# Attention's output: one half copied by ScalarE, the other added by VectorE straight from PSUM

### Which function is being tuned?

```python
# attention, B, H, S, D = 4, 8, 1152, 64
q_pool = q.reshape(B, H, S // 2, 2, D).mean(axis=3)
scores = np.matmul(q_pool, k.transpose(0, 1, 3, 2)) / np.sqrt(D)
scores = scores - np.max(scores, axis=-1, keepdims=True)
attn = np.exp(scores)
attn = attn / (np.sum(attn, axis=-1, keepdims=True) + 1e-09)
x = np.matmul(attn, v)                 # then to (B * S/2, H * D) = (2304, 512)
# two layers, w_in 512 x 2048, w_out 2048 x 512
h = x @ w_in;  x = (h * np.cos(h)) @ w_out
h = x @ w2_in; y = np.where(h > 0.0, h, np.exp(np.minimum(h, 0.0)) - 1.0) @ w2_out
```

### Which lines change?

ScalarE copies only the half of `o_ps` that lies on the other partitions. VectorE reads the half on its own partitions from `o_ps` itself when it adds the two. So the matmuls of the next group now wait for the addition and not for the copy. The addition is issued behind the slot's first subtraction and the reciprocal; before, it stood behind the third subtraction.

```diff
-            o_parts = sb("o_parts", [P, 2, NV])
+            o_parts = sb("o_parts", [P, NV])
...
-                        at_least(pe, o_copied, group)
+                        at_least(pe, o_added, group)
...
-                    nc.scalar.activation(o_parts[own, 0, :], o_ps[own, 0:NV], ACT.Copy)
-                    nc.scalar.activation(o_parts[own, 1, :], o_ps[other, 0:NV], ACT.Copy)\
+                    nc.scalar.activation(o_parts[own, :], o_ps[other, 0:NV], ACT.Copy)\
                         .then_inc(o_copied, 1)
...
                     nc.vector.tensor_tensor(x_flat[own, bass.ds(p * SQ + half * NV, NV)],
-                                            o_parts[own, 0, :], o_parts[own, 1, :], ALU.add)\
+                                            o_ps[own, 0:NV], o_parts[own, :], ALU.add)\
                         .then_inc(o_added, 1)
...
                         if k == 0 and exists(pair, "p"):
                             inverse(pair, tile)
-                    for group in ended(p, i - 1):
-                        add_parts(*group)
+                        if k == 0:
+                            for group in ended(p, i - 1):
+                                add_parts(*group)
```

### What does the profiler show before the change?

The page is one execution under the profiler, slowest core; times in us unless marked ns, Lnnn a source line. Parts: engine busy times, 40 slices in busy tenths (PEclk is TensorE's granted clock), DMA queues, the critical chain, the costliest instruction groups (busy, mean ns, idle before and its releaser), DMA issues.

```text
span 1397.9 us, 26075 instructions
## 1 busy us (share of the span) xinstructions
PE 1345.6 (96%) x8336; PEld 1275.7 (91%) x8336; DVE 964.2 (69%) x2004; ACT 806.3 (58%) x1665; POOL 583.7 (42%) x594
## 2 busy tenths in 40 slices
PE   6999999999999998799999999999999999999998
PEld 5999999999999997789999999998899999999997
DVE  5888888888888886798676777789534343433433
ACT  6989999899998896555343444455423232222322
POOL 5777777777777763672111111157311111111110
PEclk9999999999999999999999999999999999999999
DMA  3111111112111110330000000033000000000000
GB/s 119 52 51 51 51 51 53 57 51 58 52 51 51 51 47 1 106 98 23 1 0 0 0 0 0 0 91 109 28 1 23 1 23 0 23 0 23 0 23 23
DMA packets 52329, 50.34 MB, mean 36 GB/s; under 512 B 2880, under 2 KB 37696, under 8 KB 52288
## 3 DMA queue, kind: packets, MB, share of 16 engines
q1 hardware_dynamic: 52288, 49.82, 12.6%
HBM read 45.09 MB, written 4.72 MB: 36 GB/s over the span
## 4 chain that ended last, share of the span: by engine, by line
PE 49%; DVE 8%; POOL 1%; issue 1%; ACT 0%; POOLq 0%; DVEq 0%
PE y_ps L843 25%; PE h_ps L820 25%; DVE act_out L1011 3%; DVE act_out L1018 2%; POOL arg L793 1%; DVE act_out L1004 1%; DVE arg L993 1%; DVE act_out L1026 1%; ACT w_in_hi L955 0%; DVE x_lo L986 0%; POOL w_out_lo L778 0%; ACT L914 0%; DVE g_lo L1036 0%; POOL w_in_lo L778 0%; DVE stage L886 0%
## 5 line engine op out<-in xcount | busy, mean ns | idle before, releaser
L820 PE MATMUL h_ps<-x_hi,w_in_hi 128*128 128x384 f32 x768 | 259.1, 337 | 5.0 <-DVE x_lo L986 5.0
L820 PE MATMUL h_ps<-x_hi,w_in_lo 128*128 128x384 f32 x768 | 258.9, 337 | 0.0
L820 PE MATMUL h_ps<-x_lo,w_in_hi 128*128 128x384 f32 x768 | 258.4, 337 | 0.0
L367 POOL TENSOR_SCALAR probs<-probs,exp_inv 128x1152 f32<-128x1152 f32 x144 | 178.1, 1237 | 159.9 <-DVE exp_inv L561 159.9
L928 ACT ACTIVATE g_hi<-act_out 128x384 fp32r<-128x384 f32 x192 | 100.8, 525 | 245.4 <-DVE act_out L1026 204.8
L569 DVE TENSOR_SCALAR_CACHE_REDUCE probs<-score_ps 128x1152 f32<-128x1152 f32 x144 | 195.5, 1358 | 61.0 <-PE score_ps L398 57.8
L578 DVE TENSOR_TENSOR probs_lo<-ring_ps,probs_hi 128x384 fp32r<-128x384 f32 x432 | 223.3, 549 | 13.5 <-ACT probs_hi L479 10.7
L998 DVE TENSOR_SCALAR arg<-h_ps 128x384 f32<-128x384 f32 x96 | 53.5, 558 | 235.8 <-PE h_ps L820 235.8
L479 ACT ACTIVATE probs_hi<-ring_ps 128x384 fp32r<-128x384 f32 x432 | 192.2, 501 | 34.6 <-PE ring_ps L412 31.9
L412 PE MATMUL ring_ps<-ident,probs 128*128 128x128 f32 x1296 | 189.0, 280 | 13.5 <-POOL probs L367 10.1
L398 PE MATMUL score_ps<-k_t,q_t 128*128 128x384 f32 x960 | 193.2, 339 | 2.6 <-DVE probs L569 1.9
(11 more groups left out here) (69 smaller groups left out, 2747.1 us busy)
## 6 DMA issues: line engine op xcount, KB each, us to landing
k_raw<-in_k_dram SPq DMA_DIRECT2D x32, 288.0 KB, 2.8
q_raw<-in_q_dram SPq DMA_DIRECT2D x16, 576.0 KB, 4.4
v_raw<-in_v_dram SPq DMA_DIRECT2D x32, 288.0 KB, 2.8
stage<-in_moe_w_in_dram SPq DMA_DIRECT2D x32, 256.0 KB, 3.0
stage<-in_moe_w_out_dram SPq DMA_DIRECT2D x32, 256.0 KB, 2.6
out_dram<-stage SPq DMA_DIRECT2D x12, 192.0 KB, 2.1
out_dram<-stage SPq DMA_DIRECT2D x12, 128.0 KB, 2.3
out_dram<-stage SPq DMA_DIRECT2D x12, 64.0 KB, 1.8
```

Of the source, the lines that this page charges most:

```text
L367: nc.gpsimd.tensor_scalar(probs[:, r, :], probs[:, r, :], exp_inv[:, r:r + 1], 1.0, ALU.mult, ALU.mult).then_inc(probs_made, 1)
L820: last = nc.tensor.matmul(h_ps[:, j % HR, 0:TB], w_in[w][:, c, j * P:(j + 1) * P], x_split[x][:, c, :], start=(i == 0), stop=(i == len(ste ...
```

### What were the times without the change?

| what | before |
|---|---|
| time, median of 2 runs | 1,401.19 us (1,401.08 to 1,401.31) |
| span of the profiled execution | 1,397.9 us |
| TensorE (PE) busy over the span | 1,345.6 us, 96% |
| VectorE (DVE) | 964.2 us, 69% |
| ScalarE (ACT) | 806.3 us, 58% |
| GpSimd (POOL) | 583.7 us, 42% |

### What was predicted before the run?

TensorE was taken to bound the attention; stalls of 5.2 us in each of 16 pairs gave 83 us, less 5 us of swallowed idle time and some for the end pairs: 79 us slower, 1,480 us, 8 in 10 between 1,458 and 1,498.

### Faster or slower?

New time over old: 1.0524, so slower.

The kernel after takes 1,474.6 us (median of 2 runs, 1,472.2 to 1,477.0), against 1,401.2 us before: a ratio of 1.0524, with an interval of 1.0483 to 1.0565. That is 73.4 us slower. The profiled executions differ by 77.3 us, 1,475.2 against 1,397.9; the one after is the slower of its two runs, which explains why this is more than 73.4.

The account below looks back on a forecast made before the run.

Parts of the forecast that it names:

- TensorE bounds the attention: In the attention, the first 530 us or so: TensorE, busy 98.1 of 100 us, sets the pace; its waits move the end.
- The saved copy on ScalarE: In each of 64 attention groups: ScalarE loses one 406 ns copy, which is off the path.
- Four stalls per pair: Before weighted matmuls in four slots: TensorE waits 1.4, 1.2, 1.6 and 1.0 us for the addition, 5.2 us per pair.
- that of slot 1: Slot 1 of each pair: weighted matmuls at 317.39, addition over at about 318.6, so TensorE waits 1.2 us.
- VectorE can't use a stall to get ahead: In the attention slots: VectorE's next drain waits for scores behind the stalled matmuls; no separate size given.
- Small idle times swallowed: Before transposes in the attention: stalls swallow TensorE's small idle times, 5 us taken off in all.
- The sum: Over the attention: 5.2 us in 16 pairs, 83 us, less 5 us and some for first and last pairs: 79 us.
- forecast's own strongest objection: Attention: slack in TensorE's busy time makes up the later start, time stays about 1,402 us; within 2% had chance 0.05.

### Why was the prediction right?

**The main cause.** The only PSUM bank for the output is given back by VectorE's addition, where ScalarE's copy had done it, and the addition stands behind a 1.36 us drain, a guarded sum, a 0.55 us subtraction and a reciprocal in VectorE's order. TensorE, the pacing engine, waits for it 63 times, 66.2 us in all by the profile. Shown by the runs: with the addition moved alone the kernel took 1,398.6 us; with TensorE's wait changed on top, and no other line, 1,477.9 us. So the changed wait by itself costs 79 us, no less than the whole change (73.4 us, 1,474.6 against 1,401.2).

**TensorE bounds the attention.** Forecast: whatever makes TensorE wait there moves the end. It held: one of the 16 pairs of heads took 33.54 us before and 38.40 after, and 16 times 4.86 us is 77.8 us, against 77.3 us between the profiled spans. The attention is a little longer than the 530 us that the forecast gave it: its last copy starts at 557 us. The saved copy on ScalarE, 406 ns in each of 64 groups, bought nothing that the runs can tell, as forecast: with both copies kept and the same wait the kernel took 1,477.9 us, and a pair 38.43.

**Four stalls per pair.** A pair runs in nine slots, and in four of them (8, 1, 3 and 5) TensorE begins a new group of output. Forecast: it is held there for 1.4, 1.2, 1.6 and 1.0 us, together 5.2 us. That came from the place of VectorE's reciprocal in the rows before, with the addition put behind it. Measured from the moment when the scores are ready: 1.36, 1.02, 1.68 and 0.99 us, together 5.05. Three of four were within 0.1 us. The mis-sized term is that of slot 1, 0.18 us too long. The addition accounts for 0.10 us of it: it was put to end 0.65 us after the reciprocal's start, and TensorE went on 0.55 us after it. The reciprocal itself began 1.81 us after the drain, and not 1.88 as in the row before.

**VectorE can't use a stall to get ahead.** Forecast: its next drain waits for scores that stand behind the stalled matmuls. It held: its idle time before its drains of the scores rose from 57.8 to 162.9 us over the span.

**Small idle times swallowed.** Forecast: 5 us off for TensorE's small idle times before transposes, since a stall would hide them. Measured: the four stalls come to 5.05 us and the pair grew by 4.86, so 0.19 us was made up in a pair, 3 us in 16. TensorE's waits for GpSimd's probabilities fell from 10.1 to 9.4 us, and those of its weight loads from 11.8 to 5.3 us. So there was some swallowing, less than was taken off.

**The sum.** 16 times 5.2 us is 83 us, and 5 us off, with some more off for the first and last pairs, is 78 us or less; the forecast wrote 79, so its sum doesn't quite close. The 79 us stand against 77.3 us between the profiled spans and 73.4 us between the timed medians. Part of this closeness is luck: the stalls were put 0.15 us per pair too long, 2.4 us in all, and the swallowing 2 us too large, and the two nearly cancel.

**What fell.** The forecast's own strongest objection was that slack hidden in TensorE's busy time would make up for the later start and leave the time at about 1,402 us. Only 0.19 of 5.05 us per pair was made up. Two other explanations fell as well. One is that VectorE's read of PSUM costs: without that read, and with the same wait, the kernel took 1,477.9 us. The other is that moving the addition ahead of two subtractions costs: that alone gave 1,398.6 us. The place does decide the price of the wait: with the addition first in its slot the kernel of the change took 1,421.3 us, with it last 1,577.6 us.

### What carries over to other kernels?

When an instruction that frees a buffer for the bounding engine moves to another engine, price it by that engine's program order: everything that stands ahead of it in the slot is added to the time of release, however short the instruction is. Here saving a copy of 0.41 us put a release behind 1.9 us of other work (the drain's start at 311.33 to the addition's at 313.21). With one buffer and no second to turn to, the consumer that frees it belongs on the engine that gets to it first, and putting it first on the other engine is no free remedy if what it then delays (here the drain of the scores) feeds the bounding engine too: it still cost 20 us here. A second bank for the output was not tried.

### What did the runs show of the hardware?

**After some stalls of about 2 us TensorE comes back at half clock.** Stalls of 0.9 to 1.4 us left the granted clock where it was: 1.00 from 200 to 500 us of the change. With the addition put last in its slot (one run) nearly all stalls were 1.9 to 2.3 us, and the granted clock of 100 us stretches was between 0.91 and 0.95, with single microseconds at 0.50 behind a stall. The clock fell behind 27 of 63 stalls, and each of these cost 1.4 to 1.5 us on top of the stall. Stalls of 2.3 us are found on both sides. That kernel took 103 us more than the change: 64 us are longer waits, and some 39 us the lower clock.

**The same addition took 707 ns in one place of the slot and 443 in another.** In the kernel before it reads two SBUF tiles, and by form it reads

```profile
L587 DVE TENSOR_TENSOR x_t<-o_parts 64x288 f32 x56 | 39.6, 707 | 0.9
```

With the addition moved behind the first subtraction and the same two SBUF tiles, the row is

```profile
L587 DVE TENSOR_TENSOR x_t<-o_parts 64x288 f32 x56 | 24.8, 443 | 0.9
```

A slot of the kernel before has the addition under way together with two instructions of GpSimd:

```profile
310.88 1.25 POOL L367 TENSOR_SCALAR probs<-probs,exp_inv 128x1152 f32<-128x1152 f32 x1 [0.87 <-DVE exp_inv L561]
311.51 0.92 DVE L587 TENSOR_TENSOR x_t<-o_parts 64x288 f32 x1
312.09 1.62 POOL L334 TENSOR_TENSOR v_split<-v_raw,v_split 128x576 fp32r<-128x576 f32 x1
```

and the same slot with the addition moved:

```profile
311.77 0.43 DVE L587 TENSOR_TENSOR x_t<-o_parts 64x288 f32 x1
312.06 1.25 POOL L367 TENSOR_SCALAR probs<-probs,exp_inv 128x1152 f32<-128x1152 f32 x1 [0.78 <-DVE exp_inv L561]
313.27 1.42 POOL L334 TENSOR_TENSOR v_split<-v_raw,v_split 128x576 fp32r<-128x576 f32 x1
```

Started while GpSimd is at work it takes 0.92 us, and GpSimd's next instruction 1.62; started ahead of GpSimd it takes 0.43, and the other 1.42. The Trainium skill, "SBUF — State Buffer", section "Who interferes with whom", has this: a VectorE instruction with two SBUF inputs contends with a GpSimd instruction that reads SBUF, and one with at most one SBUF input does not. The traces agree on both: with one input from PSUM and the addition last in its slot, where GpSimd is at work as before, it took 449 ns (0.44 us at 314.95, with a GpSimd instruction under way from 314.32 to 315.55). It cost nothing in the kernel before, as VectorE wasn't the bound. Whether the 2.7 us that the kernel gained with the addition moved alone come from this was not tried.
